# Value products of the first sequence: from pairs of 64-column tiles to plain products on 128 columns

### What does this kernel compute?

```python
scores = scale * np.matmul(q, k.transpose(0, 1, 3, 2))        # q, k, v: (4, 8, 576, 64)
mask = (rel >= 0) & (rel < window)                            # window = 64
attn = softmax(np.where(mask, scores, -1e9))
x = np.matmul(attn, v)                                        # the value products
x = x.transpose(0, 2, 1, 3).reshape(4, 576, 512)
...                                                           # gated MLP: w_in, w_spatial, w_out
...                                                           # mixer: w_tok1, w_tok2, w_ch1, w_ch2
```

### What does the change do?

In the first sequence (b == 0) a value unit is four products, each with the 128 columns of a pair of heads stationary and the 128 turned probability columns of both heads (2 x 64) moving, over all 128 partitions of the bank. Each product so also computes one head's columns with the other head's probabilities, which nobody reads. For the other three sequences the code is as before.

```diff
@@ -1421,6 +1421,10 @@
                     pe.wait_ge(prob_back[g % 2], 64 * back_count(g))
                     keys = pT[:, g % 2, :].rearrange("k (h i p r) -> k p h i r", h=2, i=2, p=PAIRS)
                 for p in range(PAIRS):
+                    if b == 0:
+                        ins = pe.matmul(tp[:, bank, P * p:P * (p + 1)], window[:, P * p:P * (p + 1)],
+                                        keys[:, p].rearrange("k h q -> k (h q)"), start=True, stop=True)
+                        continue
                     for h in range(2):
                         c = slice(P * p + h * D, P * p + (h + 1) * D)
                         ins = pe.matmul(tp[h * D:(h + 1) * D, bank, c], window[:, c], keys[:, p, h], start=True, stop=True)
```

### Where does the old version spend its time?

The page is one execution under the profiler, slowest core; times in us unless marked ns, Lnnn a source line. Parts: engine busy times, 40 slices in busy tenths (PEclk is TensorE's granted clock), DMA queues, the critical chain, the costliest instruction groups (busy, mean ns, idle before and its releaser), DMA issues.

```text
span 642.8 us, 12134 instructions
## 1 busy us (share of the span) xinstructions
PE 631.8 (98%) x4203; PEld 578.5 (90%) x4203; DVE 439.6 (68%) x1079; ACT 300.7 (47%) x738; POOL 141.6 (22%) x238
## 2 busy tenths in 40 slices
PE   8799999999999999999999999999999999999997
PEld 7689999889998999988999999888899889898886
DVE  5787898777876878767473656776757775755534
ACT  6866356443573344753356234453344453333421
POOL 4461327531134312353009400000000000000000
PEclk9999999999999999999999999999999999999999
DMA  8946344487344873446620364332452422522412
GB/s 218 236 75 141 84 120 124 122 182 143 91 124 132 177 138 90 113 134 168 153 68 2 112 159 139 102 128 66 134 170 90 154 76 67 163 66 67 163 34 99
DMA packets 190876, 77.53 MB, mean 121 GB/s; under 512 B 127328, under 2 KB 177056, under 8 KB 190816
## 3 DMA queue, kind: packets, MB, share of 16 engines
q1 hardware_dynamic: 190816, 76.76, 45.0%
HBM read 55.49 MB, written 21.23 MB: 119 GB/s over the span
## 4 chain that ended last, share of the span: by engine, by line
PE 94%; SPq 2%; DVE 1%; issue 1%; DMA 1%; ACT 0%; POOL 0%; DVEq 0%; ACTq 0%; POOLq 0%
PE ps L1344 69%; PE ps L1456 13%; PE ps L1394 5%; PE ps L1426 3%; SPq L515 2%; PE ps L1525 1%; PE ps L1404 1%; PE ps L1368 1%; PE ps L1444 1%; PE ps L1350 1%; PE ps L1471 0%; PE ps L1470 0%; DMA att<-in_q_dram 0%; DMA out_dram<-front 0%; DVE front L1243 0%
## 5 line engine op out<-in xcount | busy, mean ns | idle before, releaser
L1344 PE MATMUL ps<-arena 128*128 128x512 f32 (+2 forms) x2052 | 387.3, 341 | 0.0
L1344 PEld LDWEIGHTS ps<-arena 128*128 128x128 f32 x2052 | 329.5, 188 | 30.3
L1344 PE MATMUL ps<-att_r,arena 128*128 128x384 f32 x504 | 101.5, 336 | 0.0
L1344 PEld LDWEIGHTS ps<-att_r,arena 128*128 128x128 f32 x504 | 90.0, 188 | 7.0
L1456 PE MATMUL ps<-arena 128*128 128x288 f32 (+1 forms) x560 | 89.4, 316 | 0.0
L1456 PEld LDWEIGHTS ps<-arena 128*128 128x128 f32 x560 | 80.4, 188 | 4.1
L707 POOL TENSOR_SCALAR att<-att,rinv 128x128 f32<-128x128 f32 x144 | 53.8, 393 | 109.5 <-DVE rinv L1045 109.5
L806 ACT ACTIVATE att<-att,nmax 128x128 f32<-128x128 f32 x144 | 55.9, 390 | 27.5 <-DVE nmax L1034 27.2
L917 ACT ACTIVATE xT<-ps 128x384 f32<-128x384 f32 x54 | 26.5, 491 | 55.8 <-PE ps L1344 55.8
L1219 DVE TENSOR_TENSOR arena<-front,arena 128x1792 fp32r<-128x1792 f32 x16 | 32.4, 2025 | 19.6 <-ACT arena L909 19.5
L1034 DVE CUSTOM_DVE_ANT_0 att<-ps,mask 128x128 f32<-128x128 f32 x144 | 33.1, 286 | 12.1 <-PE ps L1394 7.9
(11 more groups left out here) (115 smaller groups left out, 690.6 us busy)
## 6 DMA issues: line engine op xcount, KB each, us to landing
front<-in_moe_w_ch_dram SPq DMA_DIRECT2D x18, 512.0 KB, 4.8
prob_blocks<-att SPq DMA_DIRECT2D x27, 256.0 KB, 2.3
att<-prob_blocks SPq DMA_DIRECT2D x108, 64.0 KB, 2.0
u_scratch<-uy SPq DMA_DIRECT2D x16, 288.0 KB, 2.7
front<-in_moe_w_ch_dram SPq DMA_DIRECT2D x18, 256.0 KB, 2.8
front<-in_moe_w_ch_dram SPq DMA_DIRECT2D x36, 128.0 KB, 3.2
early<-u_rows SPq DMA_DIRECT2D x18, 256.0 KB, 5.8
att<-in_v_dram SPq DMA_DIRECT2D x16, 256.0 KB, 3.4
```

Of the source, the lines that this page charges most:

```text
L1344: ins = pe.matmul(dst, w[a], x[c], start=first and n == 0, stop=last and n == 2, skip_group_check=True)
```

### How fast was the old version?

| | |
|---|---|
| time, median of 3 runs | 641.67 us (641.59 to 643.0) |
| profiled execution: its time, its span | 644.6 us, 642.8 us |
| PE busy | 631.8 us (98%), 4203 records |
| PEld busy | 578.5 us (90%), 4203 records |
| DVE / ACT / POOL busy | 439.6 / 300.7 / 141.6 us |
| chain of work that ended last | PE 94%; line 1344 69%, line 1456 13%, line 1394 5%, line 1426 3% |
| granted TensorE clock, mean | 0.996 |

### What did the forecast say?

The prediction took TensorE (PE) to set the pace where the change acts: +3.4 us for nine value units less 1.3 us given back by the pause made +2.1 us, 643.8 us, range 641.7 to 645.9 us.

### Did it help?

New time over old: 0.9963, so close to no change.

| | before | after |
|---|---|---|
| median | 643.53 us (641.49 to 644.72, 10 runs) | 640.76 us (640.2 to 642.28, 10 runs) |
| ratio | | 0.9963 (95% interval 0.995 to 0.9976) |
| profiled execution: its time, its span | 644.6, 642.8 us | 640.74, 638.9 us |
| PE busy, records | 631.8 us, 4203 | 630.8 us, 4131 |
| fetches on the instruction queue q8 | 35 | 34 |

The change made the kernel faster by 2.8 us (643.53 - 640.76), 0.4% and clear of the noise by the interval. The first three runs of the kernel before, 641.67 us in the median, had been at the low end of its spread.

The account below looks back on a forecast made before the run.

Parts of the forecast that it names:

- TensorE sets the pace, and its time in the first sequence reaches the end: First sequence: added PE time should reach the end, unless a pause in the first 55 us takes it up.
- A plain value unit costs 0.38 us more, 3.4 us for nine: Nine first-sequence value units: each goes from 0.61 to 0.99 us like a scores unit, +3.4 us (+2.5 to +4.3).
- The pause gives back 1.3 us: PE's 2.52 us pause at 27.61 us: with a fixed end it swallows 1.5 us, with fixed length nothing; 1.3 us counted.
- The pause as a supply of instructions: Pause at 27.61 us: halved value-unit records could remove all 2.52 us, giving 641.1 us; chance of faster 0.05.
- scores behind value units in three places: Part of the strongest way to faster: scores units behind value units fall from 1.09 to 0.89 us, -0.6 us.

### Why was the prediction wrong?

The prediction was 643.8 us (641.7 to 645.9), 2.1 us slower than a starting value of 641.67 us; the kernel went from 643.53 to 640.76 us. **The main cause is that a pause of TensorE at 27.6 us goes away, and with it the half clock that often follows it.** In the profiled execution of the kernel before, TensorE stood for 2.52 us in the middle of four weight transposes, waiting for its next instructions as the runs told here bear out, and 3.4 us at half clock followed. With the change neither is there. Removing the tiles is not needed for that: with column tiles kept and one 1 MB load moved from 19.3 to about 24.5 us, the kernel took 640.52 us (ratio 0.9952, interval 0.9936 to 0.9969), and plain products on top of that took 641.3 us.

- **TensorE sets the pace, and its time in the first sequence reaches the end: right.** The kernel after is 3.7 us ahead at 31 us and 3.9 us ahead at the end of the profiled spans.
- **A plain value unit costs 0.38 us more, 3.4 us for nine: right in direction, almost three times too large.** From one unit's start to the next, value units went from 0.61 us to 0.82 to 0.99 us. The step that failed was to price the unit by the 0.99 us of a scores unit and to leave its neighbours as they were. From start to start, scores between two tiled units took 1.09 us, with a tiled unit on one side 0.99 us, and between two plain ones 0.89 us; transposes ahead of a tiled unit took 0.53 us (34.62 to 35.15 us) and ahead of a plain one 0.43 us (30.94 to 31.37 us). Over stretches that hold whole groups the nine units cost 0.12 + 0 + 0.49 + 0.05 + 0.41 + 0.20 = 1.3 us, 0.14 us a unit. With the load moved, the median difference was 0.8 us, within the spread of the runs. The Trainium skill, TensorEngine Tiling (Array Packing), Key Properties, says that a change of the tiling mode drains TensorE; these numbers agree that tiles cost something at both their borders, about 0.1 us at each.
- **The pause gives back 1.3 us: this is the step that gave the wrong sign.** Its end was taken as fixed and the change as filling 1.5 us of it. But TensorE does not stop at a time, it stops at an instruction: in all five traces that show the pause it stands between the third and the fourth of the same transposes. The change cuts a value unit from 32 to 16 instructions (16 matmul records and 16 weight loads to 8 and 8), so four units take 64 instructions from ahead of that place, and as many instructions of the work behind it move ahead of it: the 18 matmul records from there to the next transposes alone (28.24 to 30.94 us) are 2.7 us of work. All 2.52 us went, though the first fetch of instructions in that trace started no earlier (28.13 against 27.67 us). With only the first four units plain the pause was gone too; with only the last five plain it stayed, 2.38 us, and the kernel took 1.0017 of the time before (0.9995 to 1.004).
- **The pause as a supply of instructions: named as the strongest way to faster, at 641.1 us, with a chance of 0.05.** It is what the runs bear out. The gap's cause was "issue", it stood between instructions with no wait in the code, and the DMA engines were 88% busy over 26 to 30 us: that was enough to give this way more weight. Its sum also took 0.6 us off for scores behind value units in three places, where the first sequence has two such places; with the 1.3 us that the units cost and the whole 2.52 us gone, the starting value of 641.67 us gives 640.5 us. In the traces with the pause TensorE went on 2.2 to 2.5 us after the first fetch on the instruction queue had started, and that start moved with the data: 27.67 us before, 24.6 us with the 1 MB load issued at 34.53 and not 19.29 us, which also removed the pause, though the late weights then made a wait of 7.1 us and 648.27 us in all. With 64 semaphore increments that nobody waits for put ahead of the place, everything shifted, the fetch was served at 17.1 us and no pause came: this fits a pause that takes both a late fetch and an early arrival at the place. The Trainium skill, Runtime: NRT & Kernel Launch, Instruction fetch mechanics, says that instructions come in blocks of 16 KiB by a DMA queue of the engine's own, while the current block runs, at a cost that is mostly hidden. The trace agrees with the block (one packet of 0.02 MB, 35 of them in all and 34 after); hidden it was not here.
- **The clock was left out of the sum.** Behind the pause the granted clock was 0.66 in the mean over 30 to 35 us, which is 3.4 us at 1.2 GHz, and 1.00 after the change. So the stretch from 30.30 to 34.62 us took 4.32 us where the same work took 2.70 us after the change (28.24 to 30.94 us): 1.6 us more. A second trace of the unchanged kernel had a pause of 2.06 us with no fall of the clock and no later wait, and its span was 639.3 us against 642.8 us, only 0.4 us over the 638.9 us after the change. So the kernel before is spread (641.5 to 644.7 us in its first ten runs) by what follows the pause, and three runs at 641.67 us were a poor base. In 54 further runs of it, 35 with a mean granted clock of 0.997 or less took 643.87 us in the median and 19 with 0.999 or more took 642.26 us; all ten after the change had 0.999 or more. As an estimate across these batches, about 1.5 of the 2.8 us (642.26 - 640.76) are left where the clock did not fall, and 1.3 us (643.53 - 642.26) come from the runs in which it did.
- **The sum of the two profiled executions**, 3.9 us: pause 2.5, half clock 1.6, the wait for q at 69.2 us 0.8, less 1.3 for the plain units, makes 3.6 us; 0.3 us is not assigned.

What stays open: what asks for the fetch, and when, isn't in the trace; only when it was served is. What makes it late isn't settled either: with the tiles kept and the load issued at 24.66 us, one execution still had the fetch at 27.55 us, the pause and the half clock, and took 645.5 us. The other eleven took 639.94 to 642.37 us at a granted clock of 0.999 or more, so the half clock was not there; that they had no pause, or a short one, is inferred from their times and from one trace with the load at 26 us (0.98 us left, 640.34 us). Why the clock fell behind the pause in one trace of the kernel before and not in the other isn't settled, and whether the wait for q follows from it isn't either. The attempt to bring the pause back by padding the program failed: TensorE stood for 1.82 and 2.18 us at two of the paddings, where it had stood for 0.77 and 1.15 us, and 3.4 us at half clock followed.

### What carries over to other kernels?

An idle time of the pace-setting engine that no semaphore explains, between two instructions of one group, is a term of its own: look in the instruction queue for a fetch that ended just before it, and at how busy the DMA engines were, before pricing the change around it. A change that alters the number of instructions moves such a place against the work, and can win or lose more than the arithmetic it changes. Moving a load that is not yet needed was worth as much as the change here (640.52 against 640.76 us) and kept the tiles. And look at the granted clock of every run, not only at the profiled one, before taking a few runs as the base.

### What did the runs show of the hardware?

- A pause of 2.06 to 2.52 us for instructions, as it is read here, while the DMA engines were 88 to 94% busy (26 to 30 us), and of 0.98 us where they were 61% busy; TensorE went on 2.2 to 2.5 us after its fetch had started, although the packet itself takes about 1 us of one engine (5.9% of 16 engines over a window of 1 us).
- Behind idle times of 2.52, 2.38 and 2.18 us TensorE's granted clock fell to 1.2 GHz for 3.4 us; in one execution of the kernel before, a pause of 2.06 us had no fall behind it.
- Sixteen semaphore increments in TensorE's program went with 1.82 and 2.18 us of idle time, 0.11 to 0.14 us each; without them the idle time there was 0.77 and 1.15 us, so ahead of waits they are not free.
- The column tiles (64 columns, eight products) held TensorE for 0.61 us a unit, the plain form for 0.82 to 0.99 us, but the borders gave back all but 0.14 us of that.
